# Products of the folded w_in: one group of heads and two 128x64 matmuls at a time, against two groups and eight 64x32 matmuls at once

### What is the reference?

```python
q, k, v: (8, 8, 576, 64)   phi: (8, 8, 576, 32)      # batch, heads, sequence, head size
a    = exp(phi - max(phi, axis=2)); a = a / (sum(a, axis=2) + 1e-9)
k_m, v_m = einsum('bhsm,bhsd->bhmd', a, k), einsum('bhsm,bhsd->bhmd', a, v)   # 32 memory rows a head
p    = softmax(q @ k_m^T / sqrt(64))                  # over the 32 memory rows
x    = p @ v_m, as (4608, 512)
x    = elu(x @ moe_w_in) @ moe_w_out                  # 512 -> 2048 -> 512
h    = x @ moe2_w_in
out  = (h * clip(h + 3, 0, 6) / 6) @ moe2_w_out
```

### Which lines change?

A pair of groups of one batch is now its even heads (gi 0) and its odd heads (gi 1). In `vT`, gi 0 has partitions 0 to 63 and gi 1 has 64 to 127, for which `kvm` has an arrangement of its own. An item is now both groups of the pair against 512 columns of w_in: eight fp32 matmuls, each on 64 rows by 32 columns of the array, gi 0 into one bank and gi 1 into the next. There are 32 items. Inside the loop they go into the ATT banks, with waits of their own between `up1`'s two halves (`item_banks`), and no longer take a turn of the hidden banks; the attention stages move back by one step each, all but the first, and wait for the item's result to be read. ScalarE and VectorE read an item's two banks one after the other, ahead of the copies of the accumulators (`leave`). The loads take heads by 2h + gi.

```diff
-    PRE = 4
+    PRE = 2
...
-        vT = place("vT", [2, P], F32, at)
+        vT = place("vT", [P], F32, at)
...
-            t.kvm = place("kvm" + tag, [3, P], F32, at_kvm)
-            t.kmT = t.kvm[:, 2]
-            t.row_max = t.kvm[0:ROWS, 2]
+            t.kvm = place("kvm" + tag, [6, DH], F32, at_kvm)
+            t.kmT = t.kvm[:, 4:6].rearrange("p a b -> p (a b)")
+            t.row_max = t.kvm[0:ROWS, 4:6].rearrange("p a b -> p (a b)")
...
-        def kvm_block(t, h):
-            parity = h % 2
-            return t.kvm[h * M:(h + 1) * M, 0:2, parity * DH:(parity + 1) * DH]
+        def kvm_block(t, h, gi):
+            return t.kvm[h * M:(h + 1) * M, h % 2:2 + gi + 1:2 + gi - h % 2]
...
-        STEP_OF = (0, 1, 2, 4, 5, 6, 7, 9, 10, 11, 13)
+        STEP_OF = (0, 2, 3, 5, 6, 7, 8, 10, 11, 12, 14)
...
         def items_in(u, parity):
             if isinstance(u, int) and u == 0:
-                return {0: 4, 1: 5, 2: 6, 3: 7}
+                return {1: 2, 4: 3}
             if isinstance(u, int) and u == UNITS1 - 1:
                 return {}
-            return {6: 0, 7: 1, 9: 2, 10: 3, 12: 4, 13: 5} if parity else {0: 6, 1: 7}
+            return {9: 0, 12: 1, 15: 2} if parity else {1: 3}
         def item_index(u, parity, n):
-            return 4 * u + n + (NI // 2 if parity else 0)
-        def first_turn(u, parity):
-            if isinstance(u, int) and u == 0:
-                return PRE
-            return 20 * u + (4 if parity else 6)
-        def turns(u, parity):
-            at, found, made = 0, items_in(u, parity), []
-            for f in range(FC):
-                n = found.get(f)
-                made.append((f, at, n))
-                at += 1 if n is None else 2
-            return made
+            return 2 * u + n + (2 if parity else 0)
...
+            def attention(g, stage, t, items=None, made=0):
+                if items is not None:
+                    pe.wait_ge(w1_lo_made, 2 * items - (1 if stage == S_MAX else 0))
                 if stage == S_MAX:
...
                     pe.wait_ge(negmax_made, g + 1)
+                    if beyond(made):
+                        pe.wait_ge(w1_lo_made, made)
...
-            def item(i, n, g, at, turn):
-                gi = n % 2
-                cols = slice(n // 2 * BANK, (n // 2 + 1) * BANK)
-                if isinstance(i, int) and i < NI:
-                    pe.wait_ge(w1_in_loaded[n // 2], 16)
-                pe.wait_ge(vT_made, g + 1)
-                if beyond(turn - 1):
-                    pe.wait_ge(turn_over, turn - 1)
-                for p in range(2):
-                    lm = slice(p * 2 * M, (p + 1) * 2 * M)
-                    mm = nc.tensor.matmul(hid(at, BANK)[lm], vT[:, gi, lm], w_in_raw[:, 2 * gi + p, cols], start=True, stop=True)
+            def item(n, bank):
+                cols = slice(n * BANK, (n + 1) * BANK)
+                for h in range(MAC):
+                    for gi in range(2):
+                        rows, lm = slice(gi * DH, (gi + 1) * DH), slice(h * M, (h + 1) * M)
+                        mm = nc.tensor.matmul(ps[lm, bank + gi, 0:BANK], vT[rows, lm], w_in_raw[rows, h, cols],
+                                              start=True, stop=True)
                 mm.then_inc(item_done, 1)
-            def up1(u, f, parity, slots, at, turn):
-                pe.wait_ge(turn_over, turn - 1)
+            def item_inputs(i, n, groups):
+                if isinstance(i, int) and i < FB:
+                    pe.wait_ge(w1_in_loaded[n], 16)
+                pe.wait_ge(vT_made, groups)
+            def item_banks(u, f):
+                g = u + AHEAD
+                if f == 4:
+                    pe.wait_ge(a_sub_made, g + 1)
+                elif f == 9:
+                    pe.wait_ge(q_copied_act, nth(g, 1))
+                    pe.wait_ge(q_copied_dve, nth(g, 1))
+                elif f == 12:
+                    pe.wait_ge(p_sub_step, 2 * (g + 1))
+                elif f == 15:
+                    pe.wait_ge(pT_lo_made, g + 1)
+                elif f == 1 and beyond(u):
+                    pe.wait_ge(w1_lo_made, 2 * (2 * u + 3))
+            def up1(u, f, parity, slots, items):
+                if beyond(u * FC + f - 1):
+                    pe.wait_ge(turn_over, u * FC + f - 1)
+                if f == 0 and parity == 0:
+                    pe.wait_ge(pT_lo_made, u + 2)
+                if f == 0 and not beyond(u):
+                    pe.wait_ge(w1_lo_made, 2 * PRE)
+                if f % FS == 0 and parity == 0:
+                    pe.wait_ge(w1_lo_made, 2 * (2 * u + f // FS + 1))
                 for gi in range(2):
-                    if f == 0 and parity == 0 and gi == 0:
-                        pe.wait_ge(pT_lo_made, u + 2)
+                    if gi == 1 and f in items:
+                        item_inputs(item_index(u, parity, items[f]), items[f], u + 2 + parity)
+                        item_banks(u, f)
...
-                for f, at, n in turns(u, parity):
-                    up1(u, f, parity, um - parity, at, first_turn(u, parity) + at)
-                    if n is not None:
-                        item(item_index(u, parity, n), n, u + parity + n % 2, at + 1, first_turn(u, parity) + at + 1)
+                items = items_in(u, parity)
+                for f in range(FC):
+                    up1(u, f, parity, um - parity, items)
+                    if f in items:
+                        item(items[f], ATT)
                     if attend:
                         for stage in stages_at(f):
-                            attention(u + AHEAD, stage, A)
+                            behind = None
+                            for e in (f - 1, f - 2):
+                                if e in items and stage in (S_MAX, S_KV, S_SCORES, S_PT):
+                                    behind = item_index(u, parity, items[e]) + 1
+                            made = 0
+                            if stage == S_SUB and f - 2 in items:
+                                made = 2 * (item_index(u, parity, items[f - 2]) + 1)
+                            attention(u + AHEAD, stage, A, behind, made)
...
-                if stage in (S_SCORES, S_PT):
-                    for n in ((0, 1) if stage == S_SCORES else (2, 3)):
-                        item(n, n, n % 2, n, n)
+                if stage == S_SCORES:
+                    item_inputs(0, 0, 2)
+                    item(0, HID)
+                elif stage == S_PT:
+                    item_inputs(1, 1, 2)
+                    pe.wait_ge(w1_lo_made, 2)
+                    item(1, HID)
...
-                    nc.scalar.copy(vT[:, slot % 2], t.ps_vT).then_inc(vT_made, 1)
+                    rows = slice(gi * DH, (gi + 1) * DH)
+                    nc.scalar.copy(vT[rows], t.ps_vT[rows]).then_inc(vT_made, 1)
...
+            def item(i, n, bank):
                 act.wait_ge(item_done, i + 1)
-                nc.scalar.copy(w1_hi[n // 2][:, n % 2], hid(at, BANK)).then_inc(w1_hi_made, 1)
+                for gi in range(2):
+                    nc.scalar.copy(w1_hi[n][:, gi], ps[:, bank + gi, 0:BANK]).then_inc(w1_hi_made, 1)
...
-            def item(i, n, at):
-                dve.wait_ge(w1_hi_made, i + 1)
-                nc.vector.tensor_tensor(w1_lo[n // 2][:, n % 2], hid(at, BANK), w1_hi[n // 2][:, n % 2].bitcast(F32),
-                                        ALU.subtract).then_inc(turn_over, 1)
-            def step1(u, f, at):
+            def item(i, n, bank):
+                for gi in range(2):
+                    dve.wait_ge(w1_hi_made, 2 * i + gi + 1)
+                    op = nc.vector.tensor_tensor(w1_lo[n][:, gi], ps[:, bank + gi, 0:BANK], w1_hi[n][:, gi].bitcast(F32),
+                                                 ALU.subtract)
+                    op.then_inc(w1_lo_made, 1)
...
+            def head_of(g, gi, h):
+                return MAC * (g - gi) + 2 * h + gi
```

More of the change, by code:

```diff
@@ L47, in build @@
     FS = BANK // P
-    NI = 2 * FB
-    ITEMS = B * NI
+    ITEMS = B * FB
     KVW = 2 * DH + 1
@@ L174, in build @@
         pT_hi_made, pT_lo_made = sem("pT_hi_made"), sem("pT_lo_made")
-        item_done, w1_hi_made = sem("item_done"), sem("w1_hi_made")
+        item_done, w1_hi_made, w1_lo_made = sem("item_done"), sem("w1_hi_made"), sem("w1_lo_made")
         h_done, r_made, e_made = sem("h_done"), sem("r_made"), sem("e_made")
@@ L248, in items_in @@
             if isinstance(u, int) and u == 0:
-                return {0: 4, 1: 5, 2: 6, 3: 7}
+                return {1: 2, 4: 3}
             if isinstance(u, int) and u == UNITS1 - 1:
                 return {}
-            return {6: 0, 7: 1, 9: 2, 10: 3, 12: 4, 13: 5} if parity else {0: 6, 1: 7}
+            return {9: 0, 12: 1, 15: 2} if parity else {1: 3}
         def item_index(u, parity, n):
-            return 4 * u + n + (NI // 2 if parity else 0)
-        def first_turn(u, parity):
-            if isinstance(u, int) and u == 0:
-                return PRE
```

(119 more changed lines are left out.)

### What does the profiler show before the change?

One profiled execution on the slowest core, in us unless ns is written; L12 is line 12 of the kernel. 1 busy time (PEld: TensorE's weight loads), 2 busy tenths in 40 slices (PEclk: granted clock), 3 DMA queues, 4 the chain that ended last, 5 costly groups with the idle time before them and its releaser, 6 DMA issues.

```text
span 1618.8 us, 25445 instructions
## 1 busy us (share of the span) xinstructions
PE 1572.7 (97%) x9840; PEld 1364.0 (84%) x9840; DVE 650.2 (40%) x1163; ACT 650.4 (40%) x1363; POOL 133.5 (8%) x99
## 2 busy tenths in 40 slices
PE   4899999999999999999999999999999999999999
PEld 3688989979899898998998888888888888888887
DVE  3455555555555555545343222222322222223222
ACT  2565555545555455555663222222222222222222
POOL 0320000000000000000273010000101010101000
PEclk9999999999999999999999999999999999999999
DMA  9422222222222232202230000101010101010000
GB/s 246 131 52 67 53 60 47 56 55 52 60 59 46 54 66 51 61 23 101 83 120 2 29 24 0 53 0 52 0 52 0 52 0 52 0 52 0 15 11 26
DMA packets 178101, 79.50 MB, mean 49 GB/s; under 512 B 152400, under 2 KB 160592, under 8 KB 178000
## 3 DMA queue, kind: packets, MB, share of 16 engines
q1 hardware_dynamic: 168528, 76.07, 17.8%
q10 hardware_dynamic: 9472, 2.07, 0.8%
HBM read 59.24 MB, written 18.87 MB: 48 GB/s over the span
## 4 chain that ended last, share of the span: by engine, by line
PE 90%; DVE 4%; ACT 3%; issue 2%; ACTq 1%; POOL 0%; DVEq 0%
PE ps L281 27%; PE ps L283 27%; PE ps L282 27%; PE ps L352 3%; PE ps L331 2%; PE ps L302 2%; PE ps L320 1%; DVE kvm L588 1%; ACT g L501 1%; DVE g_lo L652 1%; ACT g L499 1%; DVE g L645 1%; DVE w_lo L638 1%; PE ps L337 1%; ACT g_hi L507 0%
## 5 line engine op out<-in xcount | busy, mean ns | idle before, releaser
L281 PE MATMUL ps<-g_hi,w_out_lo 128*128 128x288 f32 x1024 | 313.9, 307 | 1.1 <-POOL w_out_lo L724 0.7
L282 PE MATMUL ps<-g_lo,w_out_hi 128*128 128x288 f32 x1024 | 301.6, 295 | 0.0
L283 PE MATMUL ps<-g_hi,w_out_hi 128*128 128x288 f32 x1024 | 301.6, 295 | 0.0
L513 ACT ACTIVATE g<-ps,one_half 128x512 f32<-128x512 f32 x144 | 99.3, 690 | 465.7 <-PE ps L283 465.7
L658 DVE SCALAR_TENSOR_TENSOR g<-g,ps 128x512 f32<-128x512 f32 x144 | 99.1, 688 | 450.7 <-ACT g L513 450.7
L281 PE MATMUL ps<-x_hi,w_in_lo 128*128 128x512 f32 x576 | 224.1, 389 | 0.0
L283 PE MATMUL ps<-x_hi,w_in_hi 128*128 128x512 f32 x576 | 224.1, 389 | 0.0
L282 PE MATMUL ps<-x_lo,w_in_hi 128*128 128x512 f32 x576 | 224.1, 389 | 0.0
L281 PE MATMUL ps<-w_out_hi,g_lo 128*128 128x512 f32 x576 | 224.1, 389 | 0.0
L282 PE MATMUL ps<-w_out_lo,g_hi 128*128 128x512 f32 x576 | 224.1, 389 | 0.0
L283 PE MATMUL ps<-w_out_hi,g_hi 128*128 128x512 f32 x576 | 224.1, 389 | 0.0
(11 more groups left out here) (108 smaller groups left out, 1951.0 us busy)
## 6 DMA issues: line engine op xcount, KB each, us to landing
layer_out<-y_sb SPq DMA_DIRECT2D x16, 576.0 KB, 3.1
x_raw<-layer_out SPq DMA_DIRECT2D x9, 1024.0 KB, 6.8
kv<-in_k SPq DMA_DIRECT2D x60, 144.0 KB, 3.3
kv<-in_v SPq DMA_DIRECT2D x60, 144.0 KB, 3.4
q<-in_q SPq DMA_DIRECT2D x60, 144.0 KB, 2.9
w_in_raw<-in_moe_w_in SPq DMA_DIRECT2D x8, 1024.0 KB, 11.1
w_out_raw<-in_moe_w_out SPq DMA_DIRECT2D x8, 1024.0 KB, 6.7
out<-out_sb SPq DMA_DIRECT2D x8, 1024.0 KB, 5.1
```

What stands on the lines that cost most here:

```text
L281: nc.tensor.matmul(dst, a_lo, b_hi, start=first, stop=False)
L282: nc.tensor.matmul(dst, a_hi, b_lo, start=False, stop=False)
L283: return nc.tensor.matmul(dst, a_hi, b_hi, start=False, stop=last)
L513: nc.scalar.activation(g2[f % 2][:], hid(f, BLOCK), ACT.Relu, bias=one_half[:, 0:1], scale=1.0 / 6.0).then_inc(e_made, 1)
```

### What were the times without the change?

| what | value |
|---|---|
| time, median of 3 (lowest to highest) | 1622.52 us (1620.53 to 1623.47) |
| the profiled execution: its own time, span | 1620.48 us, 1618.8 us |
| granted TensorE clock, mean | 0.998 |
| busy: PE, DVE, ACT, POOL | 1572.7 us (97%), 650.2 us (40%), 650.4 us (40%), 133.5 us (8%) |
| chain that ended last, by engine | PE 90%, DVE 4%, ACT 3%, issue 2% |
| PE L352 (item) | 256 records, 69.4 us busy, 3% of the chain |
| PE L302 (kv, 96x32 parts, 129 columns) | 768 records, 24.2 us (set A) and 2.6 us (set B) |
| PE L331 (scores) | 384 records, 33.2 us and 2.2 us |

### What was predicted before the run?

The prediction took TensorE, busy for 97% of the span, as the bound: 34 us from items plus 10 from waits less 4 for new waits, 40 us, taken as 38, gave 1584 us, 8 times in 10 between 1570 and 1602.

### Faster or slower?

Run time went down by 1.8%.

| | kernel before | changed kernel |
|---|---|---|
| time, median (lowest to highest) | 1622.57 us (1620.53 to 1623.47) | 1593.03 us (1590.77 to 1593.43) |
| ratio, 95% interval | 1 | 0.9818 (0.9806 to 0.9830) |
| span of the profiled execution | 1618.8 us | 1591.4 us |
| granted TensorE clock, mean | 0.998 | 0.993 |
| busy: PE, DVE, ACT | 1572.7, 650.2, 650.4 us | 1546.1, 645.8, 648.6 us |

The change is worth 29.5 us, 1.8%. First what answers to the earlier trace rows: the timeline of TensorE around an item in the changed kernel (start us, us, what).

The account below looks back on a forecast made before the run.

Parts of the forecast that it names:

- The main cause: TensorE, where the items run: busy for 97% of the span and in program order, so an item's time there is paid in full.
- The price of an item: On TensorE: a pair costs 1.3 to 1.4 us in place of 2.4, about 1.05 us x 32 = 34 us less.
- The waits: TensorE's waits: leaving the hidden banks' ring removes most of 6.2 us, the later stage for the maximum most of 3.7 us.
- waits for an item's result in the attention's banks: Scores stage one step after an item: may wait some 0.3 us in each of about 14 units, 4 us lost.
- The start: Prologue and unit 0: four of the 32 items, 4 us, and some of the prologue's idle time were to go.

### Why was the prediction right in direction and range, and 8.5 us too high in the gain?

The prediction was 1584 us, between 1570 and 1602, from a gain of 38 us; the changed kernel took 1593.03 us against 1622.57 before, a gain of 29.5. The loop of the first layer gave what was forecast; some 9 us were lost where the prediction looked for a gain or for nothing.

**The main cause, and it was forecast.** An item is the product of v_m with 512 columns of w_in, and a unit is half a batch's tokens in the first layer. TensorE is busy for 97% of the span and works in program order, so the time that the products of v_m with w_in take there is paid in full. Before, two groups cost two items of 1.23 us each; now one item of eight 64x32 parts does both in 1.24 us, because its sixteen records overlap (1.09 us, as four records took 1.08). TensorE was busy 35.4 us with them in place of 69.4. With both groups' items put back to four matmuls of 128x64, all else as changed, the kernel took 1606.99 us, TensorE was busy 63.9 us with them, and a pair of units away from the edges of the loop took 96.54 us, against 93.80 with eight parts and 99.17 in the kernel before. So the eight parts are worth 2.74 us of the 5.37 us that a pair of units gains; of the other 2.63 us, 1.4 are waits that are gone, told below, and about as much comes from having one item in place of two. The Trainium skill, page TensorEngine Tiling (Array Packing), section Tiling Modes, lists 64x32 as eight independent tiles that can execute in parallel; by that page the parts overlap, and the trace agrees, with 16 records in 1.09 us.

**The price of an item was right, a little high.** The prediction took 2.4 us for two items, 1.3 to 1.4 for one of eight parts, and a saving of 1.05 us. Reckoned the same way (start to start, less the usual 0.13 us, plus 0.1 us of restart) the new item costs 1.2 us and saves 1.2. The run with four matmuls of 128x64 divides that: each item of two groups is 0.84 us shorter by the parts, and the rest, about 0.35 us, goes with one passage into and out of the product in place of two. The same page of the Trainium skill says, in the same section, that a change of tiling mode drains TensorE. In the traces the item's first record starts 0.22 us after the matmul before it, and the second matmul behind the item 0.24 us after the first, where such matmuls otherwise follow each other at 0.13 us; no run tells how much of that is such a drain.

**The waits were right.** That items no longer take turns of the two hidden banks, and that attention takes its maximum a step later, was to bring most of 9.9 us; in units 7 and 8 the kernel before has such waits of 0.52, 0.55 and 0.31 us, 1.4 in each pair, and the changed one has none of them. The price, waits for an item's result in the attention's banks, was put at 4 us; the two steps behind an item are 0.36 and 0.26 us longer than with 128x64 matmuls, 0.6 us in each pair of units, 4.3 us in seven. In all, items and waits were to give 35 us in units 1 to 14; but for what is lost at the jumps back of TensorE's loop, these units are 36.8 us shorter. From there to the 27.4 us between the profiled executions 9.4 us are missing: 2.0 at the start, 3.2 at those jumps and 4.15 in the second layer.

**The start was the first miss.** The prediction counted four of the 32 items, 4 us, and some idle time in the prologue and unit 0. It got nothing that can be told from chance: against the kernel before, unit 1 starts 2.0 us later in the profiled execution of the changed kernel, and 0.3 us earlier in that of the changed kernel with 95 more instructions ahead of its TensorE code. Less work for TensorE brings nothing where it then waits for something else. In unit 0 VectorE gets phi of the next group by transfer, reduces it in about 1.5 us, and TensorE stands at step 2 for what follows, an item's subtractions last (3.21 us). With the two items of unit 0 moved to later steps it stood there still, 1.64 us for the reduction, and the time did not change (1594.24 us against 1593.03). The granted clock adds to it. Busy times and clock (the third number from the end of a line is the clock: 0.51 and 1.00) from 54 to 60 us, in the changed kernel and then in the one before:

```profile
54.00:60.00 6.00, 4.60 (x20) 4.61 (x21) 2.83 (x6) 3.33 (x8) 2.56 (x2) 0.51 1.01 368
```
```profile
54.00:60.00 6.00, 4.24 (x29) 3.02 (x29) 3.27 (x6) 3.84 (x9) 1.67 (x2) 1.00 0.77 290
```

After the idle 3.21 us TensorE has the lower of its two levels (1.2 GHz) until about 61 us, and its matmuls follow each other at 0.24 us in place of 0.13. The kernel before stands for at most 1.20 us at once in unit 0, and keeps the full clock from 50 us on. Both have the lower level for a time between 40 and 50 us too, behind waits of 3.13 us (before) and 3.98 us (changed); granted on average were 0.66 and 0.52. That transfer and reduction alone hold the start was argued from these lines and not tried.

**The code's place was the second miss, and the larger.** Nothing in the prediction spoke of it. The changed kernel's second layer takes 794.35 us in place of 790.20, though it does the same work. With 95 more instructions ahead of everything, all of them waits for what has happened, where TensorE has nothing to do for 8.9 us, the same kernel (the shifted one, below) took 1583.99 us: its second layer was back at 790.16 us, the three stalls at the edges of that loop (3.7 us) were gone, and the instruction queue moved 3 packets after 950 us in place of 31; the kernel before has 5 and no stall. Two more versions, with 128x64 matmuls and with the items of unit 0 moved, have 31 packets each, three stalls (5.1 and 4.2 us) and second layers of 796.0 and 795.3 us. In the first layer, units next to a jump back are longer than like ones by 6.7 us in the changed kernel and by 3.7 us in the shifted one; the kernel before has 3.5. Together the place cost about 7 us. A round of the second layer's loop has 1,536 matmuls and weight loads (384 matmuls for each of two blocks of tokens, and as many loads).
**What stays open:** what part of the start is chance (its transfers arrive at other times in each profile), and what makes the jumps back in the first layer dear or cheap. There only the sums at a few places were seen: 3.5 us before, 6.7 changed, 3.7 shifted, about 1.4 with 128x64 matmuls, and about 7 with the items of unit 0 moved. In the shifted kernel two waits of 1.7 us remain there, which the profile puts down to an item's subtraction and not to "issue".

### What carries over to other kernels?

On an engine that is busy throughout and works in order, a product with few rows and columns is worth splitting until it fills the whole array: read from start to start of the neighbours what it costs, and expect parts on other rows and columns to be free as long as their records overlap (here each half of the rows had a bank of its own; sharing one was not tried). Count such a gain only for stretches in which that engine sets the pace, and leave the prologue out. Before a difference of half a per cent is credited to a change, compare the stages that it did not touch: a loop of some 1,500 instructions can cost 4 us more for where its code lies.

### What did the runs show of the hardware that was not expected?

- Sixteen matmul records of 64x512 on eight parts of the array took 1.09 us, as long as four records of 128x512 on two parts (1.08 us). Eight records on two parts took 1.94 us.
- The place of unchanged TensorE code was worth about 7 us in 1593: with 95 more instructions at the start the kernel took 1583.99 us, of the 9 us some 7 at the edges of loops. The sign is the instruction queue's packets: 31 after 950 us, against 3.
- An idle stretch of 3.2 us in unit 0 was followed by more than 5 us of work at the lower clock (0.51 granted from 54 to 60 us), in which each matmul took nearly twice its time to follow the last (0.24 us against 0.13).
